# Attention and two Strassen MLPs on one core: three buffers and four starting points for GpSimd's preparation of the second MLP's weights

**Profile.** The page is one execution under the profiler, slowest core; times in us unless marked ns, Lnnn a source line. Parts: engine busy times, 40 slices in busy tenths (PEclk is TensorE's granted clock), DMA queues, the critical chain, the costliest instruction groups (busy, mean ns, idle before and its releaser), DMA issues.

```text
span 1609.9 us, 29225 instructions
## 1 busy us (share of the span) xinstructions
PE 1592.6 (99%) x11174; PEld 1566.1 (97%) x11174; DVE 1121.8 (70%) x1612; ACT 787.4 (49%) x1269; POOL 531.1 (33%) x756
## 2 busy tenths in 40 slices
PE   9999999999999999999999999999999999999999
PEld 8999999999999999999999999999999999999999
DVE  4745667756785786679258479578688588588685
ACT  2322344544354444435234465575575575565663
POOL 6877886014665566566663000000000000000000
PEclk9999999999999999999999999999999999999999
DMA  8989899799899999989998878787788788788775
GB/s 296 305 285 342 298 384 353 256 311 351 310 352 374 339 334 365 351 309 327 343 363 308 265 287 285 254 311 268 271 297 278 266 306 270 263 316 258 257 284 171
DMA packets 132427, 489.51 MB, mean 304 GB/s; under 512 B 14529, under 2 KB 53697, under 8 KB 103233
## 3 DMA queue, kind: packets, MB, share of 16 engines
q1 hardware_dynamic: 100352, 408.33, 72.2%
q0 software_dynamic: 14752, 46.68, 7.5%
q10 hardware_dynamic: 17184, 32.64, 5.8%
HBM read 406.32 MB, written 81.26 MB: 303 GB/s over the span
## 4 chain that ended last, share of the span: by engine, by line
PE 89%; DVE 6%; issue 2%; DMA 2%; ACT 1%; ACTq 0%; DVEq 0%
PE banks L938 16%; PE banks L940 15%; PE banks L939 15%; PE banks L960 10%; PE banks L961 10%; PE banks L962 10%; PE banks L822 2%; PE banks L824 2%; PE banks L823 2%; PE banks L792 1%; DVE split_lo L1712 1%; DMA ring<-w_in_split 1%; PE banks L813 1%; PE banks L801 1%; PE banks L861 1%
## 5 line engine op out<-in xcount | busy, mean ns | idle before, releaser
L938 PE MATMUL banks<-combo_hi,ring 128*128 128x384 f32 x1512 | 513.3, 339 | 5.6 <-DMA ring<-w_in_split 2.4
L940 PE MATMUL banks<-combo_hi,ring 128*128 128x384 f32 x1512 | 506.4, 335 | 0.0
L939 PE MATMUL banks<-combo_lo,ring 128*128 128x384 f32 x1512 | 505.9, 335 | 0.0
L960 PE MATMUL banks<-split_hi,ring 128*128 128x384 f32 x1092 | 365.6, 335 | 2.3 <-DVE split_lo L1712 2.0
L962 PE MATMUL banks<-split_hi,ring 128*128 128x384 f32 x1092 | 364.9, 334 | 0.0
L961 PE MATMUL banks<-split_lo,ring 128*128 128x384 f32 x1092 | 364.9, 334 | 0.0
L938 PEld LDWEIGHTS banks<-combo_hi,ring 128*128 128x128 f32 x1512 | 284.3, 188 | 9.6 <-DMA ring<-w_in_split 3.3
L939 PEld LDWEIGHTS banks<-combo_lo,ring 128*128 128x128 f32 x1512 | 284.5, 188 | 0.0
L940 PEld LDWEIGHTS banks<-combo_hi,ring 128*128 128x128 f32 x1512 | 284.2, 188 | 0.0
L1227 ACT ACTIVATE chain<-banks 128x384 f32<-128x384 f32 x324 | 157.6, 488 | 251.2 <-PE banks L940 248.1
L1712 DVE TENSOR_TENSOR split_lo<-g,split_hi 128x768 fp32r<-128x768 f32 x219 | 216.2, 995 | 39.5 <-ACT split_hi L1304 38.1
(11 more groups left out here) (141 smaller groups left out, 2204.5 us busy)
## 6 DMA issues: line engine op xcount, KB each, us to landing
ring<-w_out_split SPq DMA_DIRECT2D x119, 1024.0 KB, 6.3
ring<-w_in_split SPq DMA_DIRECT2D x108, 1024.0 KB, 6.5
ring<-w_in_split SPq DMA_DIRECT2D x108, 768.0 KB, 7.5
ring<-w_out_split SPq DMA_DIRECT2D x35, 512.0 KB, 6.3
tile_in<-q_k_dram ACTq DMA_DIRECT2D x43, 384.0 KB, 7.4
w_in_split<-weights SPq DMA_DIRECT2D x36, 256.0 KB, 4.4
x_raw<-x_scratch SPq DMA_DIRECT2D x24, 384.0 KB, 7.0
raw<-pieces_dram POOLq DMA_DIRECT2D x69, 128.0 KB, 5.7
```

Source lines behind the costliest of these rows:

```text
L938: pe.matmul(ps, w_lo, hi, start=first and k == 0, stop=False, skip_group_check=more)
L939: pe.matmul(ps, w_hi, lo, start=False, stop=False, skip_group_check=more)
L940: last = pe.matmul(ps, w_hi, hi, start=False, stop=k == 1, skip_group_check=more)
L960: pe.matmul(ps[:, j, :], w_lo, hi, start=first and k == 0, stop=False, skip_group_check=more)
```

**Timings so far.**

- median of three executions: 1609.7 us (1608.69 to 1611.84)
- the profiled execution's own time: 1611.76 us
- its span: 1609.9 us
- TensorE (PE) busy: 1592.6 us (99%)
- VectorE, ScalarE, GpSimd busy: 1121.8, 787.4, 531.1 us
- GpSimd's first load and last store for the second MLP: issued at 351.96 and 866.77 us
- second MLP's first ring load: issued at 891.28 us
- traffic of all DMA queues: 489.51 MB, mean 304 GB/s

**Computes.**

```python
def _attn_ref(q, k, v):            # 8 batches, 8 heads, 576 tokens, head size 64
    scores = scale * np.matmul(q_c, k_c.transpose(0, 1, 2, 4, 3))   # in chunks of 64 tokens
    scores = scores - np.max(scores, axis=-1, keepdims=True)
    attn = np.exp(scores)
    attn = attn / (np.sum(attn, axis=-1, keepdims=True) + 1e-09)
    return np.matmul(attn, v_c)

def _moe_ref(x, w_gate, w_val, w_out):     # 4608 tokens, 512 -> 1536 -> 512
    gate = 1.0 / (1.0 + np.exp(-(x @ w_gate)))
    return gate * (x @ w_val) @ w_out

def _moe2_ref(x, w_in, w_out):             # 4608 tokens, 512 -> 2048 -> 512
    h = x @ w_in
    g = np.where(h >= 1, h, np.where(h <= -1, 0.0, (h + 1) ** 2 / 4))
    return g @ w_out
```

**Patch.** The operands of pieces 18 to 33 rotate through three buffers (`prep_a`, `prep_b` and a new `prep_c` of 2 KB per partition) in place of two. The scratch of the DMAs that GpSimd issues is cut from 4096 to 2048 to make room. GpSimd's sixteen pieces come in four groups of four: a group begins once the first product of unit 0 of pass 1, 2, 3 or 4 is done, where before all sixteen ran in one row from unit 2 of pass 1 on. The second MLP's first ring load waits for the first eight pieces only (`w2_in`), and the load of its first output weights for all sixteen. VectorE gets waits in pass 5 before it writes over the places of the buffers and raw quarters.

```diff
+        prep_c = sb("prep_c", [P, U])
...
-        prep2_stored = [sem(f"prep2_stored{b}") for b in range(2)]
+        prep2_stored = [sem(f"prep2_stored{b}") for b in range(3)]
...
-            return (prep_a, prep_b)[(at - MADE_1) % 2][:, :], prep2_stored[(at - MADE_1) % 2], (at - MADE_1) // 2
+            return (prep_a, prep_b, prep_c)[(at - MADE_1) % 3][:, :], prep2_stored[(at - MADE_1) % 3], (at - MADE_1) // 3
...
-                elif p == MLP1 and n == 0:
-                    for b in range(2):
-                        sp.wait_ge(prep2_stored[b], DMA * 7 * (PIECES - PIECES_1) // 2)
+                elif p == MLP1 and n in (0, 2 * n_units(p)):
+                    operands = 7 * 8 if n == 0 else 7 * (PIECES - PIECES_1)
+                    for b in range(3):
+                        sp.wait_ge(prep2_stored[b], DMA * ((operands - b + 2) // 3))
...
+                if piece >= PIECES_1 and (piece - PIECES_1) % 4 == 0:
+                    pool.wait_ge(product_done, product(1 + (piece - PIECES_1) // 4, 0, ORDER_1[0]))
                 if piece == PIECES_1:
-                    pool.wait_ge(product_done, product(1, 2, 1))
...
+                if p == MLP1 and m == 6:
+                    for b in range(3):
+                        dve.wait_ge(prep2_stored[b], DMA * ((7 * (PIECES - PIECES_1) - b + 2) // 3))
                 dve.tensor_tensor(g2[:, 0:4:3, m, :], h1[:, :, :], r1[:, :, :], op=ALU.max).then_inc(g1_ready, 1)
...
+                if p == MLP1 and kp == 2:
+                    dve.wait_ge(prep_split, MADE)
...
-    nc = bacc.Bacc("TRN2", target_bir_lowering=False, num_devices=1, dynamic_dma_scratch_size=4096)
+    nc = bacc.Bacc("TRN2", target_bir_lowering=False, num_devices=1, dynamic_dma_scratch_size=2048)
```

**Outcome.** Run time stayed within half a per cent, down by 0.36%.

The changed kernel takes 1603.12 us (median; 1597.09 to 1605.66) against 1609.88 us (1607.0 to 1613.42) for the kernel before, with 8 runs of each: a ratio of 0.9964 with a 95% interval of 0.995 to 0.9977. It is faster by 0.36%, some 5.8 us.

The account below looks back on a forecast made before the run. TensorE was taken to bound the kernel where the change acts. Output stages -1, pass 4's unit stage +1.5 and passes 1 to 3 +0.5 summed to +1 us: 1610.7 us, no change that counts, range 1606 to 1615.5 us.

Parts of the forecast that it names:

- What quiet output stages give back: Output stages: free of GpSimd's transfers, they return at most 1 us of the 2.0 us TensorE waits for VectorE.
- denser transfers in the unit stages: Unit stages: GpSimd's faster transfers delay ring loads, costing 1.5 us in pass 4 and perhaps 0.5 us in passes 1 to 3.
- GpSimd is not on TensorE's path: Whole kernel: GpSimd's last store leaves at 866.77 us, before the first dependent load at 891.28 us; freeing it gains nothing by itself.
- A group of four pieces: Passes 1 to 4: with the third buffer, four pieces take some 95 us instead of 129, about fitting a unit stage.
- A DMA share of 0.95: Pass 4's unit stage: already 347 GB/s at this share, so another 2.4 MB means 7 us of transfer, 1.5 us on the ring.
- The way named to the other side: Pass ends and pass 5's start: quiet output stages return up to 5 of 6.5 us idle, giving 1605 us; chance of faster 0.2.

**Why the prediction was wrong.**

The prediction was 1610.7 us with a range of 1606 to 1615.5, no change that counts. Measured were 1603.12 us, ratio 0.9964 (0.995 to 0.9977), outside the range on the fast side. Two steps failed. What quiet output stages give back was held to 1 us, since only GpSimd's transfers were counted as reaching TensorE and not its arithmetic; it measured 3.1 us. And denser transfers in the unit stages were charged 2 us, 1.5 of them in pass 4, which became shorter.

**The main cause.** The change takes GpSimd's arithmetic out of the output stages. There VectorE makes `split_lo` just ahead of TensorE, and it has little room: before, it was busy 150.4 of 170 us in the four stages of passes 1 to 4. When GpSimd computes at the same time, VectorE's additions and subtractions of two operands in SBUF take longer. In passes 1 to 4 the largest group of those that make `split_lo` fell from a mean of 1104 ns before to 976 ns after (the lines by form, 340 to 895 us):

```profile
L1712 DVE TENSOR_TENSOR split_lo<-g,split_hi 128x768 fp32r<-128x768 f32 x60 | 65.6, 1104 | 16.5 <-ACT split_hi L1304 16.5
```

```profile
L1720 DVE TENSOR_TENSOR split_lo<-g,split_hi 128x768 fp32r<-128x768 f32 x60 | 58.2, 976 | 25.4 <-ACT split_hi L1307 25.4
```

The same line of the kernel before has a mean of 952 ns from 960 to 1500 us, where GpSimd does nothing:

```profile
L1712 DVE TENSOR_TENSOR split_lo<-g,split_hi 128x768 fp32r<-128x768 f32 x118 | 111.5, 952 | 6.1 <-ACT split_hi L1304 4.8
```

There the single ones last 0.945 to 0.960 us; in passes 1 to 4 they last 0.942 to 1.882 us. The timeline before shows it on single instructions (start, length):

```profile
425.82 1.50 DVE L1692 TENSOR_TENSOR g<-g 128x768 f32<-128x768 f32 x1
427.25 1.84 DVE L1574 TENSOR_TENSOR x_raw<-x_raw 128x768 f32<-128x768 f32 x1
429.01 0.55 DVE L1615 TENSOR_TENSOR hg<-banks,chain 128x384 f32<-128x384 f32 x1
429.47 0.54 DVE L1609 TENSOR_TENSOR hv<-banks,chain 128x384 f32<-128x384 f32 x1
...
432.51 0.95 DVE L1704 TENSOR_TENSOR s<-g 128x768 f32<-128x768 f32 x1
...
425.40 1.10 POOL L752 TENSOR_TENSOR prep_a<-raw,prep_a 128x256 fp32r<-128x256 f32 x1
...
427.51 0.75 POOL L739 TENSOR_TENSOR raw<-raw 128x256 f32<-128x256 f32 x1
428.32 1.02 POOL L748 CAST prep_b<-raw 128x256 fp32r<-128x256 f32 x1
429.42 0.75 POOL L752 TENSOR_TENSOR prep_b<-raw,prep_b 128x256 fp32r<-128x256 f32 x1
...
433.42 1.17 POOL L748 CAST prep_a<-raw 128x256 fp32r<-128x256 f32 x1 [2.29 <-DMA w_in_split<-prep_a]
```

At 432.5 us GpSimd waits for a store and the instruction takes 0.95 us; at 425.8 and 427.2 us GpSimd computes, and instructions of the same kind and size take 1.50 and 1.84 us. The additions at 429.0 and 429.5 us, which read one operand from PSUM, keep their 0.55 us beside a GpSimd copy and a GpSimd subtraction. The Trainium skill says so in "SBUF — State Buffer", section "Who interferes with whom": a VectorE instruction with two SBUF inputs contends with a GpSimd instruction that reads SBUF, and one with at most one SBUF input does not (outside the two-port modes). The trace agrees.

That it is the place of this arithmetic and nothing else in the change was shown by taking the parts apart. With the same groups begun eight units later the kernel took 1620.21 us (ratio 1.0072). The four starting points with two buffers gave 1607.29 us (1.0001), the three buffers without the groups 1611.32 us (1.0025), the smaller scratch alone 1606.52 us (0.9996). Over the output stages, GpSimd's arithmetic without its transfers made them 179.5 us in all (1613.02 us, 1.0037), and the transfers without the arithmetic left them at 166.4 us, which is their undisturbed length, at 381 to 393 GB/s. (Each ratio is to the kernel before as it ran beside that experiment, 1607.7 to 1608.0 us.)

**Its size.** Against the two traces of the old schedule (170.87 and 171.35 us) the output stages after take 3.1 us less, over half of the measured 5.8 us. The unit stages of passes 1 to 4 give another 1.0 us. The start of pass 5 gave 3.0 us between the two traces, but the kernel with the smaller scratch alone had 61.79 us there, 0.35 us from the 61.44 us after, and GpSimd is idle there in either schedule; how much of that part belongs to the change stays open, as does what remains of the measured gain. The 3.0 us themselves are found. In pass 5 VectorE waits for a store of `y` to `x_scratch` to land, and TensorE waits behind it: the store took 9.2 us from its issue to VectorE's start before, 8.1 us with the smaller scratch alone and 7.7 us after. TensorE waited 2.33 us for it before and 0.83 us after, and before, it then ran at half clock for some 3 us, which cost another 1.5 us. Between the trace with the smaller scratch alone and the one after, 4.1 us apart in span, the output stages differ by 3.4 us, the unit stages of passes 1 to 4 by 1.0, pass 5 by 0.35, and the time ahead of pass 1 by 0.5 us the other way.

The stretching has not gone from the kernel, it lies elsewhere: the largest VectorE instruction of two SBUF operands in the unit stages of the first MLP (`g<-hg,hv`, 128x768) went from a mean of 1200 ns to 1273 ns between 340 and 895 us. No wait that the profile names of TensorE is for this instruction.

Point by point:

- GpSimd is not on TensorE's path, freeing it gains nothing by itself, and only what its transfers do to the ring reaches the end. Right as to its own waits: the third buffer alone made the kernel slower. Wrong in what it left out: GpSimd's arithmetic acts on the path through VectorE.
- A group of four pieces takes some 95 us and fits about into a unit stage. Right: after, the four groups took 101, 94, 94 and 93 us, from the first load or copy to the last store, in unit stages of 102, 102, 101 and 91 us. The fourth began 9 us after its stage's first load and so ended 12 us into the output stage, at 856 us, where some 860 us had been forecast.
- Quiet output stages give back at most 1 us, bounded by the 2.0 us that TensorE waited for VectorE. This step failed: the term measured 3.1 us. The bound took the named waits of one execution alone. The undisturbed stage is 41.60 us, and before they were 42.84, 41.99, 43.64 and 42.40 us, 4.5 us above it in all; the named waits are under half of that. The rest is in pauses that the waits do not show in full. A matmul's record lasts 0.33 us while the next one starts after 0.17 us, so a pause is counted as idle only from there on, and a short one not at all:

```profile
738.08 0.34 PE L962 MATMUL banks<-split_hi,ring 128*128 128x384 f32 x1
739.04 0.45 PE L960 MATMUL banks<-split_hi,ring 128*128 128x384 f32 x1 [0.62 <-DVE split_lo L1712]
739.32 0.34 PE L961 MATMUL banks<-split_lo,ring 128*128 128x384 f32 x1
```

The starts stand 0.96 and 0.28 us apart in place of 0.17 and 0.17: 0.90 us lost for a named 0.62. By starts, eight such pauses cost 4.3 us in the four stages before, and only four of them are among the named waits.

- Denser transfers in the unit stages cost 2 us, 1.5 of them in pass 4. Wrong in sign for pass 4: its unit stage took 90.67 us in place of 92.42 (91.26 with the smaller scratch alone). For passes 1 to 3 the traces give no clear answer: 305.11 us against 304.43 and 305.52 us for the two traces of the old schedule. The DMA engines took 368 GB/s in place of 351 in pass 4 at a share of 0.99, and TensorE waited 0.6 us in place of 2.4. A DMA share of 0.95 was read as a full pipe; it was not. What came late was the ring at the start of a pass while GpSimd transfers there: with the groups eight units later TensorE waited 8.3 us for the ring, 6.0 of them in three waits that ended 10 to 11 us after a pass's first ring load, and with transfers alone 3.0 us, all in waits that ended 9 to 10 us after one. The kernel before has one of 1.7 us there, in pass 4, and the changed kernel none.
- The way named to the other side, quiet ends of passes for 1605 us, was the nearest to what came (1603.12 us), but for another reason: it took the crowd of transfers as the cause, and in output stages transfers alone cost nothing.

**What to carry to other kernels.**

An engine with slack is not harmless when its arithmetic lengthens the instructions of one that has none: compare the same instruction's length in stretches with and without the neighbour before calling it off the path. Here the trace of the kernel before was enough, 1104 ns against 952 ns for one line. Put GpSimd's arithmetic where VectorE mostly reads PSUM or has idle time, and size buffers so that it ends there; a faster rate without the right place can cost time. Take the room for gain from a stage's undisturbed length (here 41.60 us, which pass 0 shows), not from the sum of the waits that the profile names.

**What the runs showed of the hardware.**

GpSimd's instructions take longer in the overlap too. With its arithmetic alone over the output stage, GpSimd's 256-column copy took 1.01 us in place of 0.40 and its subtraction 1.33 in place of 0.73. Its transfers at 381 to 393 GB/s left VectorE's subtractions at 0.95 to 0.96 us.

A longer wait of TensorE costs twice. With the arithmetic alone over the output stage it waited 2.46 us for `split_lo`, and then:

```profile
878.67 0.66 PE L963 MATMUL banks<-split_hi,ring 128*128 128x384 f32 x1 [2.46 <-DVE split_lo L1719]
879.13 0.53 PE L964 MATMUL banks<-split_lo,ring 128*128 128x384 f32 x1
...
878.00:882.00 4.00, 3.33 (x10) 3.36 (x11) 4.00 (x4) 1.07 (x2) 3.79 (x4) 0.58 0.26 101
```

The matmuls followed each other every 0.32 us, twice the usual 0.17, for some 3 us: the granted clock was at the lower of its two levels, 1.2 GHz, and some 1.5 us were lost by it. The same came after waits of 2.33 us (before, pass 5, at 920.6 us), 2.56, 2.73 and 2.71 us (the groups eight units later) and 1.90 us (three buffers without the groups, at 593.4 us), and not after another one of 1.90 us (the groups eight units later, at 652.3 us). These runs do not show what parts the two. From 320 to 1000 us in the eight traces it came after no shorter wait.
